# Two multilayer stages behind a short convolution: TensorE's steady work cut into products on half of the array's rows, issued in pairs

## What was changed

From step 2 to step 117 every product on TensorE uses 64 of the 128 rows of the array, and two such products, one on each half, are issued after one another into different PSUM banks. Each sum is thus built in two passes with the halves exchanged; a semaphore of TensorE's own stands between them. The up-projection has 9 pairs, the down-projections of both stages are interleaved in 20 pairs. The high part of x's last 64 channels is copied to the other 64 rows (`xs_again`) so that each half can form its piece. The split of stage 2's x moves up to the end of the step before, the slope of the denominator goes behind the first power on ScalarE, and the result's transposes move one step later. `convolve`, `transpose_x` and `transpose_out` have counterparts by half rows.

```diff
+ROWS_FROM = 2
+AHEAD, LATE = 2, (8, 10)
+FIRST_CONV_BY_ROWS, FIRST_XT_BY_ROWS = 3, 2
+
+CONV_AT, XT_AT, SPLIT_AT, FOLD_AT, OUT_AT = 7, 6, 7, 2, 3
...
+        xs_again = sb("xs_again", [P, COLS], F32R)
+        x2_rest = out_cm[DR:P, 1, :]
...
+        def ends_block(n):
+
+            return n % STEPS == SPLIT_AT - 1 and 0 < (n + 2) // STEPS < BLOCKS - 1
...
-            def reciprocal(n):
+            def inverse_root(n):
+                act.wait_ge(s_den, n + 1)
+                nc.scalar.activation(rec_of(n)[:, :], den_of(n)[:, :], ACT.Abs_reciprocal_sqrt,
+                                     bias=one[:, 0:1]).then_inc(s_rsq, 1)
+
+            def square(n):
                 r = rec_of(n)[:, :]
-                act.wait_ge(s_den, n + 1)
-                nc.scalar.activation(r, den_of(n)[:, :], ACT.Abs_reciprocal_sqrt,
-                                     bias=one[:, 0:1]).then_inc(s_rsq, 1)
                 act.wait_ge(s_rsq, n + 1)
                 nc.scalar.activation(r, r, ACT.Square).then_inc(s_rec, 1)
...
+            def x2_again(c):
+
+                act.wait_ge(s_x2_hi, c + 1)
+                nc.scalar.activation(xs_again[DR:P, :], xs[1][0:DR, 2, :].bitcast(F32), ACT.Copy).then_inc(s_x2_again, 1)
+
+            def xt_again(c):
+
+                act.wait_ge(s_xt_hi, 2 * c + 2)
+                nc.scalar.activation(xs_again[0:DR, :], xs[0][DR:P, 2, :].bitcast(F32), ACT.Copy).then_inc(s_xt_again, 1)
...
-                if phase == SPLIT_AT and n >= -1:
-                    split_x2((n + 1) // STEPS)
+                if n == -1:
+                    split_x2(0)
+                if phase == FOLD_AT and runs(o0, BLOCKS):
+                    out_leaves(o0)
                 if n >= 0:
                     absolute(n)
+                if n > 0 and runs(conv_block(n), BLOCKS) and n != CONV_2:
+                    copy_conv(conv_block(n))
                 if phase == XT_AT and n > -LEAD and runs(m0 // STEPS, BLOCKS):
                     split_xt(m0 // STEPS)
+                if n >= 0:
+                    first_power(n)
+                if phase == XT_AT and n > -LEAD and runs(m0 // STEPS, BLOCKS):
+                    xt_again(m0 // STEPS)
                 if phase == OUT_AT and runs(o0, BLOCKS):
                     out_copies(o0)
-                if n >= 2 and phase != CONV_AT:
+                if n >= 0:
                     slope(n)
-                if runs(conv_block(n), BLOCKS) and n != CONV_2:
+                if phase == SPLIT_AT and 0 <= (n + 1) // STEPS < BLOCKS - 1:
+                    x2_again((n + 1) // STEPS)
+                if n < 0 and runs(conv_block(n), BLOCKS):
                     copy_conv(conv_block(n))
-                if n >= 0:
-                    first_power(n)
-                    if phase == CONV_AT or n < 2:
-                        slope(n)
                 act.wait_ge(s_h1, m0 + 1)
...
                 for j in range(*split_with(m0)):
                     split_hi(j)
                 if n >= 0:
-                    reciprocal(n)
-                if phase == FOLD_AT and runs(o0, BLOCKS):
-                    out_leaves(o0)
+                    inverse_root(n)
+                if ends_block(n):
+                    split_x2((n + 2) // STEPS)
+                if n >= 0:
+                    square(n)
...
+                wait(dve, s_acc2 if n >= TAIL else s_hi2_used, n - 1)
...
+            def convolve_by_rows(c, first):
+
+                if first:
+                    pe.wait_ge(s_x, 16 * (4 * c + 3))
+                else:
+                    pe.wait_ge(s_conv_first, c - FIRST_CONV_BY_ROWS + 1)
+                for h in range(HEADS):
+                    for rows in range(2):
+                        half = rows if first else 1 - rows
+                        here = slice(rows * DR, CROWS if rows else DR)
+                        g = half * HEADS + h
+                        last = T.matmul(conv_ps(c, half)[:, h], band[here, g, 0:CT], x_tok[here, :, g * G:(g + 1) * G],
+                                        start=first and h == 0, stop=not first, skip_group_check=True)
+                last.then_inc(s_conv_first if first else s_conv, 1)
...
+            def transpose_out_by_rows(c, first):
+
+                if first:
+                    pe.wait_ge(s_out_a, c + 1)
+                    wait(pe, s_out_v, moved_dve(c))
+                else:
+                    pe.wait_ge(s_ot_first, c + 1)
+                for top in (0, 1) if first else (1, 0):
+                    for t in range(2):
+                        for rows in range(2):
+                            here = half_rows(rows)
+                            tile = t + 2 * (rows if first else 1 - rows)
+                            o = out_ps(c)[:, tile // 2, tile % 2 * D:(tile % 2 + 1) * D]
+                            g = out_cm[here, top, tile * P:(tile + 1) * P]
+                            if top == 0:
+                                last = T.transpose(o[:, rows * DR:(rows + 1) * DR], g, eye[here, here])
+                            else:
+                                last = T.matmul(o[:, P:D], g, eye[here, here], start=first and t == 0, stop=not first,
+                                                skip_group_check=True)
+                last.then_inc(s_ot_first if first else s_ot, 1)
...
+            def half_rows(rows):
+                return slice(rows * DR, (rows + 1) * DR)
+
+            def up_row_term(m, pair0, dst, rows, half, j):
+
+                here = half_rows(rows)
+                f = 2 * (pair0 % STEPS) + half
+                x_part = xs_again[here, :] if j == 4 and rows == m else xs[m][here, (0, 0, 1, 2, 2)[j], :]
+                return T.matmul(dst[:, half, :], wa[m][here, (0, 1, 0, 2, 3)[j], f * P:(f + 1) * P], x_part,
+                                start=(j == 0 and rows == half), stop=(j == 3 and rows != half))
+
+            def up_rows_first(m, pair0, dst, ready, done):
+
+                for j in range(5):
+                    ready(j)
+                    up_row_term(m, pair0, dst, 0, 0, j)
+                    last = up_row_term(m, pair0, dst, 1, 1, j)
+                last.then_inc(done, 1)
+
+            def up_rows_second(m, pair0, dst, first, count, done):
+
+                pe.wait_ge(first, count)
+                for j in range(4):
+                    up_row_term(m, pair0, dst, 1, 0, j)
+                    last = up_row_term(m, pair0, dst, 0, 1, j)
+                last.then_inc(done, 1)
+
+            def down_first(n, begin, end):
+
+                k2, k1 = n - LAG2, n + LEAD - LAG1
+                for j in range(begin, end):
+                    if j == 0:
+                        wait(pe, s_acc2, k2)
+                        pe.wait_ge(s_acc1, k1)
+                        pe.wait_ge(s_hi2, k2 + 1)
+                        pe.wait_ge(s_hi1, k1 + 1)
+                    if j == 4:
+                        pe.wait_ge(s_lo2, k2 + 1)
+                        pe.wait_ge(s_lo1, k1 + 1)
+                    if j in (0, 6):
+                        if k2 == 0:
+                            pe.wait_ge(s_conv_a if j == 0 else s_conv_b, 3 if j == 0 else 1)
+                        elif k2 % STEPS == 0:
+                            pe.wait_ge(s_out_a if j == 0 else s_out_v, k2 // STEPS)
+                        if k1 % STEPS == 0:
+                            pe.wait_ge(s_x2_lo, 2 * (k1 // STEPS) - (j == 0))
+                    down_term(1, k2, 0, j, k2 % STEPS == 0)
+                    last = down_term(0, k1, 1, j, k1 % STEPS == 0)
+                    if j in (5, 9):
+                        last.then_inc(s_down_first, 1)
+
+            def down_second(n, begin, end):
+
+                k2, k1 = n - LAG2, n + LEAD - LAG1
+                for j in range(begin, end):
+                    if j in (0, 6):
+                        pe.wait_ge(s_down_first, 2 * (n - ROWS_FROM) + (1 if j == 0 else 2))
+                    last_2 = down_term(1, k2, 1, j, False)
+                    last_1 = down_term(0, k1, 0, j, False)
+                    if j == 7:
+                        last_2.then_inc(s_hi2_used, 1)
+                if end == 10:
+                    last_2.then_inc(s_acc2, 1)
+                    last_1.then_inc(s_acc1, 1)
+
+            def down_term(m, pair0, rows, j, start):
+
+                here = half_rows(rows)
+                low, bank, w_at, half = ((0, 0, 0, 0), (0, 0, 2, 0), (0, 0, 0, 1), (0, 0, 2, 1), (1, 0, 0, 0),
+                                         (1, 0, 0, 1), (0, 1, 1, 0), (0, 1, 1, 1), (1, 1, 1, 0), (1, 1, 1, 1))[j]
+                g = ((hi1, lo1), (hi2, lo2))[m][low][pair0 % 2]
+                w = wb[m][here, 2 * (pair0 % STEPS) + half, w_at * P:(w_at + 1) * P]
+                return T.matmul(acc[m][:, bank, :], w, g[here, half * COLS:(half + 1) * COLS], start=start and j in (0, 6),
+                                stop=pair0 % STEPS == STEPS - 1 and not start and j in (5, 9), skip_group_check=True)
...
+                by_rows = n >= ROWS_FROM
+
```

(152 more changed lines are left out.)

11 lines of the change are left out of this document (2 added, 9 removed).

## The computation

```python
w = softmax(weight)                                  # 8 heads x 7 taps
x = conv(x_padded, w)                                # (8192, 192)
h = x @ w_in1                                        # (8192, 2048)
x = np.maximum(0.01 * h, h) @ w_out1                 # (8192, 192)
h = x @ w_in2
P = a[0] + a[1] * h + a[2] * h * h + a[3] * h ** 3
Q = 1.0 + np.abs(b[0]) * np.abs(h) + np.abs(b[1]) * h * h
return (P / (Q + 1e-6)) @ w_out2
```

## Baseline

| | |
|---|---|
| time, median of 3 runs | 1261.08 us (1260.04 to 1263.06) |
| profiled execution, span | 1260.0 us, 15048 instructions |
| TensorE products, busy | 1240.5 us (98%), 5856 |
| TensorE weight loads, busy | 1031.4 us (82%), 5856 |
| VectorE, ScalarE, GpSimd, busy | 1039.0, 1042.8, 612.7 us |
| stretch 598 to 754 us (two blocks): TensorE products, loads | 156.0, 129.6 us |
| the same stretch: VectorE, ScalarE, GpSimd | 129.0, 130.7, 79.4 us |
| the same stretch: granted TensorE clock | 1.00 |

### Profiler output for the unedited kernel

The page is one execution under the profiler, slowest core; times in us unless marked ns, Lnnn a source line. Parts: engine busy times, 40 slices in busy tenths (PEclk is TensorE's granted clock), DMA queues, the critical chain, the costliest instruction groups (busy, mean ns, idle before and its releaser), DMA issues.

```text
span 1260.0 us, 15048 instructions
## 1 busy us (share of the span) xinstructions
PE 1240.5 (98%) x5856; PEld 1031.4 (82%) x5856; DVE 1039.0 (82%) x911; ACT 1042.8 (83%) x1026; POOL 612.7 (49%) x270
## 2 busy tenths in 40 slices
PE   8999999999999999999999999999999999999987
PEld 7888888888888888888888888888888888878866
DVE  6678888887887888878788888878878888787898
ACT  6788888888888888888888888888888888888886
POOL 0054554455455445444545544554554454455575
PEclk9999999999999999999999999999999999999989
DMA  9200000000000000000000000000000000000000
GB/s 212 64 14 1 21 7 1 26 1 27 1 1 27 1 26 2 1 26 1 27 1 18 10 1 26 1 27 1 1 27 1 27 1 1 14 1 14 1 1 25
DMA packets 24147, 21.37 MB, mean 17 GB/s; under 512 B 1715, under 2 KB 22797, under 8 KB 24077
## 3 DMA queue, kind: packets, MB, share of 16 engines
q1 hardware_dynamic: 23933, 20.32, 6.0%
q10 hardware_dynamic: 144, 0.10, 0.0%
HBM read 14.12 MB, written 6.29 MB: 16 GB/s over the span
## 4 chain that ended last, share of the span: by engine, by line
PE 94%; DVE 4%; ACT 1%; issue 1%; DMA 1%; SPq 0%; DVEq 0%
PE h L916 44%; PE acc L938 9%; PE acc L939 9%; PE acc L945 9%; PE acc L955 9%; PE acc L956 9%; PE h L858 2%; PE h L874 1%; DVE hi L730 1%; PE h L886 1%; PE acc L916 1%; PE h L885 1%; DMA pol<-in_moe_w_in 1%; DVE den L736 0%; DVE den L742 0%
## 5 line engine op out<-in xcount | busy, mean ns | idle before, releaser
L916 PE MATMUL h<-xs,wa 128*128 128x512 f32 x2520 | 602.2, 390 | 5.0 <-DVE pol L742 2.2
L410 POOL TENSOR_TENSOR den<-den,rec 128x1024 f32<-128x1024 f32 x123 | 297.1, 2416 | 626.2 <-DVE den L742 413.7
L916 PEld LDWEIGHTS h<-xs,wa 128*128 128x128 f32 x2520 | 471.3, 188 | 107.9 <-DVE pol L750 4.9
L415 POOL TENSOR_TENSOR lo<-den,rec 128x1024 fp32r<-128x1024 f32 x122 | 294.8, 2417 | 0.0
L730 DVE SCALAR_TENSOR_TENSOR hi<-pol,coef_a,rec 128x1024 fp32r<-128x1024 f32 x118 | 151.5, 1284 | 117.2 <-issue 75.4
L938 PE MATMUL acc<-hi,wb 128*128 128x512 f32 x496 | 197.3, 398 | 1.6 <-DVE hi L730 1.6
L955 PE MATMUL acc<-lo,wb 128*128 128x512 f32 x496 | 193.4, 390 | 0.7 <-POOL lo L415 0.7
L939 PE MATMUL acc<-hi,wb 128*128 128x512 f32 x496 | 193.3, 390 | 0.0
L956 PE MATMUL acc<-lo,wb 128*128 128x512 f32 x496 | 193.1, 389 | 0.0
L491 ACT ACTIVATE rec<-h 128x1024 f32<-128x1024 f32 x123 | 126.4, 1027 | 75.8 <-PE h L916 75.8
L756 DVE TENSOR_TENSOR lo<-h,hi 128x1024 fp32r<-128x1024 f32 x127 | 155.0, 1220 | 35.7 <-ACT hi L552 34.4
(11 more groups left out here) (136 smaller groups left out, 1017.8 us busy)
## 6 DMA issues: line engine op xcount, KB each, us to landing
out<-out_tok SPq DMA_DIRECT2D x15, 384.0 KB, 2.8
spare<-in_x SPq DMA_DIRECT2D x16, 247.5 KB
rec<-in_moe_w_out SPq DMA_DIRECT2D x4, 384.0 KB, 10.4
spare<-in_x SPq DMA_DIRECT2D x16, 82.5 KB
spare<-in_x SPq DMA_DIRECT2D x16, 78.0 KB
pol<-in_moe_w_out SPq DMA_DIRECT2D x3, 384.0 KB, 9.8
den<-in_moe_w_in SPq DMA_DIRECT2D x2, 512.0 KB, 10.5
rec<-in_moe_w_in SPq DMA_DIRECT2D x4, 256.0 KB, 9.9
```

Source lines behind the costliest of these rows:

```text
L410: nc.gpsimd.tensor_tensor(den_of(n)[:, :], den_of(n)[:, :], rec_of(n)[:, :], ALU.mult).then_inc(s_den, 1)
L415: nc.gpsimd.tensor_tensor(lo2[n % 2][:, :], den_of(n)[:, :], rec_of(n)[:, :], ALU.mult).then_inc(s_lo2, 1)
L916: return T.matmul(dst[:, half, :], lhs, xs[m][:, part, :], start=(j == 0), stop=(j == 4))
```

## A guess before measuring

The prediction took TensorE, busy the whole stretch from 598 to 754 us, as the limit: 1261.1 - 52.7 (two products less in each of 116 steps) + 2 (stalls) = 1210.4 us, forecast as 1210 us, range 1168 to 1258.

## Measured

Change in run time: -2.2%.

The changed kernel takes 1233.58 us (median of 4 runs, 1231.3 to 1235.26) beside 1262.07 us (median of 4 runs, three of them those of the table above) for the kernel before on the same chip: ratio 0.9778, 95% interval 0.9758 to 0.9799, some 28 us faster. The profiled execution spans 1233.5 us with 24636 instructions in place of 15048.

The account below looks back on a forecast made before the run.

Parts of the forecast that it names:

- a dearer pair: TensorE's pairs, strongest way to a slower kernel: 0.245 us a pair gives about 1288 us; chance of slower 0.19.
- A pair of half-height products costs one full-height product: TensorE, steps 2 to 117: each half-height pair assumed to cost 0.227 us, as one full-height product did.
- the loads follow in turn: TensorE's weight loads: two in turn at 0.085 us each need 0.17 us and still hide under 0.227.
- Two products less in 116 steps are worth 52.7 us: TensorE's up-projections: nine pairs for ten products, 0.454 us less a step, 52.7 us over 116 steps.
- Stalls of 2 us in all: Whole kernel: 2 us of stalls added because ScalarE gets busier; TensorE's waits on itself taken to cost little.
- ScalarE as the next limit: ScalarE rises from 131 of 156 us to about 91% busy; it would hold the time at about 1170 us.
- the chain through the polynomial freed by the later slope: Chain freeing stage 2's PSUM: 8.25 us against a step of 8.6; slope behind the first power leaves 7.0 us.

## Afterwards

### Why the prediction was right in direction and mechanism while the gain came out at half

The forecast was 1210 us, 1168 to 1258; 1233.58 us was measured, 28 us less than before where 51 were forecast (52.7 from two products less a step, less 2 of stalls). The main cause of the gain is the two products that each of 116 steps no longer needs: put back alone, as a tenth pair in each up-projection, they made the steady part 49.0 us longer. The forecast had the upper half of its range for a dearer pair, which did not occur; that the loss which did occur also fell inside the range is partly luck.

- **A pair of half-height products costs one full-height product.** Right. 16 pairs take 3.63 us, 0.227 us each. The strongest way to a slower kernel, a dearer pair, did not occur: not only products but weight loads of the two halves run beside each other, their starts 3 or 4 ns apart. The forecast let the loads follow in turn (0.17 us), which was too careful. The Trainium skill, "TensorE: Matmul & The Clock Gate", "Measured speedup vs the span model", gives about 4 ns for each further tile; this trace agrees, with 3 or 4 ns.
- **Two products less in 116 steps are worth 52.7 us.** Right as the main cause. With a tenth pair put back into each up-projection, the kernel took 1283.84 us, and its steady part was 49.0 us longer than in the changed kernel. The work removed is a corner of the split products (low times low of the last 64 channels) that full height could not leave out. With full-height products and the rest of the change kept the kernel took 1272.67 us, 0.8% more than the kernel before: the gain comes from the half rows alone.
- **Stalls of 2 us in all.** This is the step that failed. From the profiled executions the gain was 26.5 us, so some 26 us of the 52.7 went back. Taken as steps from one kernel to the next: the new order on the other engines costs 8.0 us in the steady part, steps 1 to 118 (1124.6 against 1116.6 us, both at full height); half-height products and their order, with the same 40 products or pairs a step, cost 9.7 us more (1134.3 us); the two pairs give 49.0 of 52.7 us. The part behind step 118 is 5.5 us longer, and it is 5.3 us longer (81.0 us for 75.7) with full-height products too. 52.7 - 3.7 - 8.0 - 9.7 - 5.5 + 0.7 (a shorter start) = 26.5 us.
- **ScalarE as the next limit, and the chain through the polynomial freed by the later slope.** The wrong engine was looked at. ScalarE was forecast about 91% busy and is at 87% from 598 to 754 us (135.2 of 156 us); VectorE rose from 129.0 to 146.7 us there, and it holds a quarter of the chain. The forecast added up the chain from |h| to the polynomial (8.25 us) and missed the ring through GpSimd: its first and second product, then VectorE's quotient, back product and residue, and GpSimd again. In the kernel before the ring took 8.81 us, hidden under steps of 9.07 us. With VectorE's order and GpSimd's wait put back and the pairs kept, it took 8.78 us in a plain step where TensorE needs 8.61, and 10.3 to 12.6 us where VectorE's extra work of a block falls into it; the kernel took 1288.05 us, 2.1% more than before the change. So this reordering is the price for making use of the shorter step, and not a gain by itself; the splits of x, which the change moved too, stayed at their new places here, and their share was not separated. What the later slope is worth was not shown: it was never put back alone.
- **Where the reordering costs.** Without the wait GpSimd's products run beside VectorE's instructions that read two tiles in SBUF, and these end 1.08 us behind GpSimd: the residue takes 1.58 us for 1.285 in the steady part. At the start of the tail three instructions of this kind take 2.40, 3.30 and 2.60 us, together 4.5 us more than they took before the change. About 1 us of the tail's 5.5 is the clock: where it was granted at half, ten products took 4.10 and 3.92 us in the changed kernel and once 4.65 us in the kernel before, for 2.27 at full clock. With order and wait put back the tail was 73.8 us, for 75.7 before the change. No product on its chain ran at half clock, and the 2.4 us which that cost the kernel before is about the difference. So the stretching goes when order and wait are put back together; neither was put back alone with that effect.
- **The waits in the steps of the transposes and the convolution.** TensorE stands still there for about 1.2 us a block (pairs fill both PSUM banks at once, so the first has to wait for both banks' readers). Filling the first place with three other pairs left the time at 1232.27 us and the block at 74.27 us for 74.38: the idle time moved behind VectorE's polynomial and its low part of stage 1's leaky value. Counted from TensorE's starts, what neighbouring products are further apart than 0.227 us comes to 0.85 us a block with the new order at full height and to 1.28 us with half-height products and the tenth pair. So of the 0.6 us a block that makes up the 9.7 us, 0.4 is such standstill; the rest was not separated.

### What to carry to other kernels

Where operands are kept as high and low parts and a contraction of 192 leaves a corner of useless product, half-height pairs can leave it out, and the pair itself costs no more than one full product. Here each pair went to two banks and all steady work stayed at half height; no run tried it otherwise. Before counting the slots as time, add up every ring that passes through other engines, the slow one above all: here a ring at 97% of the old step (8.81 of 9.07 us) was longer than the new one (8.61 us), and had to be opened first. A wait between two engines and the order of the instructions that feed it belong together: GpSimd's wait for the residue, put back alone, cost 267 us, nine times what the whole change had gained.

### What the runs showed of the hardware

- Two half-height products and their two weight loads run in the time of one: 0.227 us a pair in all of this kernel's plain steps, starts 3 or 4 ns apart.
- A VectorE instruction with two SBUF inputs makes hardly any headway while GpSimd's two-input product runs: started during it, it ends 1.08 us behind it and is booked as busy (2.29 us for 1.28). In the kernel before the quotient's high part often starts just where GpSimd's product ends, and the time before it is booked as waiting for "issue" (10.3 us from 598 to 754 us). With one input in PSUM it takes 1.28 us either way. It holds the other way round too: where VectorE's instruction started 0.08 us ahead at 1174.17 us, GpSimd's product took 3.40 us for 2.40. VectorE's busy share of 92% therefore holds standstill. The Trainium skill, "SBUF — State Buffer", "Summary: rules for kernel authors", says that of two such instructions the second to issue blocks until the first is done; the trace agrees, with the numbers above.
